# A gated linear attention kernel: even and odd PSUM columns of the first two score rounds share one pick, and two steps move in the order

### Which function is being tuned?

```python
for t in range(S):                                   # S = 768, D = 48
    state = alpha[:, :, t, :, None] * state + np.einsum('bhd,bhe->bhde', k[:, :, t], v[:, :, t])
    y[:, :, t] = np.einsum('bhd,bhde->bhe', q[:, :, t], state)
```

### What was edited?

Round 0 and round 1A of one pair now run back to back, after round 4. Round 0 writes the even columns of a chunk's 64 and round 1A the odd ones (a stride of two elements in PSUM), and a single predicated copy of 768 elements a partition, with a mask of 64 columns, replaces two picks of 384. Round 1B, with its own pick, moves behind round 5 of the other pair. The key transposes then stand between rounds 1B and 2, the outer products between rounds 2 and 3, and round 3 directly ahead of `intra`. On VectorE the pick of round 1B and level 2 come after level 6, and the first queries of the next pair go between levels 2 and 3. Semaphore counts follow.

```diff
     s = np.arange(C)[:, None]
+    t = np.arange(C)[None]
     n = np.arange(HALF)[None]
-    cols = [s == 2 * n, s // 2 == n]
+    cols = [(s <= t) & (s // 2 == t // 2)]
     for L in (2, 4, 8, 16):
         cols.append(s // L == 2 * (n // L))
     one = np.concatenate(cols, axis=1).astype(np.int32)
     return np.ascontiguousarray(np.concatenate([one, one], axis=0))
 
 
-MASK_W = 6 * HALF
+MASK_W = C + 4 * HALF
...
-        R0_AT, R1A_AT, R1B_AT, R2_AT = (0, 0), (0, 0), (0, 1), (0, 0)
+        R1B_AT, R2_AT = (0, 0), (0, 0)
...
                 sp.wait_ge(k_early, 3 * E + 1)
-                sp.wait_ge(q_early, 4 * E + 1)
+                sp.wait_ge(q_first, 2 * E + 1)
                 load_rows(al, alpha, N, al_ld)
                 sp.wait_ge(k_odd, E + 1)
-                sp.wait_ge(r_early, 5 * E + 2)
+                sp.wait_ge(r_early, 4 * E + 1)
                 load_rows(kr, k, N, k_ld)
-                sp.wait_ge(q_early, 4 * E + 2)
+                sp.wait_ge(q_first, 2 * E + 2)
                 load_rows(qr, q, N, q_ld)
...
-            def round0(i):
+            def pair_round(keys, queries, odd):
+
+                for cp in range(CC):
+                    for p in range(2):
+                        for h in range(2):
+                            c = 2 * cp + p
+                            dst = ps[p * C:p * C + C, h, cp * C:cp * C + C].rearrange("s (n two) -> s n two", two=2)
+                            mm = pe.matmul(dst[:, :, odd], keys[h * HB:h * HB + D, c * C:c * C + C], halves(queries, h, c, 1)[:, :, odd, 0],
+                                           start=True, stop=True)
+                return mm
+
+            def round1(i, par):
 
                 pe.wait_ge(k_ld, 32 * i + 32)
                 pe.wait_ge(q_ld, 32 * i + 32)
-                later(pe, p_early, 4 * i)
-                score_round(R0_AT, kr, qr, 1, 0, r_early)
-
-            def round1(i, par):
-
+                later(pe, p_early, 3 * i)
+                pair_round(kr, qr, 0)
                 pe.wait_ge(k_early, 3 * i + 1)
                 pe.wait_ge(k_odd, i + 1)
-                pe.wait_ge(p_early, 4 * i + 1)
-                score_round(R1A_AT, K[par], qr, 1, 1, r_early)
-                pe.wait_ge(q_early, 4 * i + 2)
+                pair_round(K[par], qr, 1).then_inc(r_early, 1)
+
+            def round1b(i, par):
+
+                pe.wait_ge(q_first, 2 * i + 2)
+                pe.wait_ge(p_early, 3 * i + 1)
                 score_round(R1B_AT, K[par], Q[par], 2, 1, r_early)
 
             def round2(i, par):
 
                 pe.wait_ge(k_early, 3 * i + 2)
-                pe.wait_ge(q_early, 4 * i + 3)
-                pe.wait_ge(p_early, 4 * i + 3)
+                pe.wait_ge(q_early, 2 * i + 1)
+                pe.wait_ge(p_early, 3 * i + 2)
                 score_round(R2_AT, K[par], Q[par], 4, 1, r_early)
...
-            def body(j, par, has_p=True, has_l=True, has_n=True):
-
-                L, E, N = j, j + 1, j + 2
+            def body(j, par, has_p=True, has_l=True):
+
+                L, E = j, j + 1
                 if has_l:
                     round4(L, par)
                 round1(E, 1 - par)
@@ -468,14 +481,13 @@
                     inter(j - 1)
                 if has_l:
                     round5(L, par)
+                round1b(E, 1 - par)
+                if has_l:
+                    keys_back(L, par)
                 round2(E, 1 - par)
                 if has_l:
-                    keys_back(L, par)
+                    outer_products(L)
                 round3(E, 1 - par)
-                if has_l:
-                    outer_products(L)
-                if has_n:
-                    round0(N)
                 if has_l:
                     intra(L, par)
...
-            def diagonal(i, par):
+            def pick1(i, par):
 
                 later(dve, intra_mm, i - 1)
-                dve.wait_ge(r_early, 5 * i + 1)
-                pick(R0_AT, 0, sc[par], 1, 0, p_early)
-
-            def pick1(i, par):
-
-                dve.wait_ge(p_early, 4 * i + 1)
-                dve.wait_ge(r_early, 5 * i + 3)
-                pick(R1A_AT, 1, sc[par], 1, 1, p_early)
-                dve.wait_ge(p_early, 4 * i + 2)
-                pick(R1B_AT, 2, sc[par], 2, 1, p_early)
+                dve.wait_ge(r_early, 4 * i + 1)
+                nc.vector.copy_predicated(sc[par][:].rearrange("p h c t -> p h (c t)"),
+                                          mask_sb[:, 0:C].unsqueeze(1).unsqueeze(1).to_broadcast([P, 2, CC, C]),
+                                          ps[:, 0:2, 0:CC * C]).then_inc(p_early, 1)
+
+            def pick1b(i, par):
+
+                dve.wait_ge(p_early, 3 * i + 1)
+                dve.wait_ge(r_early, 4 * i + 2)
+                pick(R1B_AT, 0, sc[par], 2, 1, p_early)
...
-                if has_e:
-                    diagonal(E, 1 - par)
                 if has_l:
                     pick4(L, par)
                     level5(L, par)
                 if has_e:
                     pick1(E, 1 - par)
-                    level2(E, 1 - par)
                 if has_l:
                     level6(L, par)
                 if has_e:
+                    pick1b(E, 1 - par)
+                    level2(E, 1 - par)
+                if has_n:
+                    first_queries(N, par)
+                if has_e:
                     level3(E, 1 - par)
                     pick2(E, 1 - par)
-                if has_n:
-                    first_queries(N, par)
```

More of the change, by code:

```diff
@@ L211, in build @@
         k_odd, k_early, k_late = sem("k_odd"), sem("k_early"), sem("k_late")
+        q_first = sem("q_first")
         q_early, q_late, qf_even = sem("q_early"), sem("q_late"), sem("qf_even")
@@ L387, in round3 @@
                 pe.wait_ge(k_early, 3 * i + 3)
-                pe.wait_ge(q_early, 4 * i + 4)
+                pe.wait_ge(q_early, 2 * i + 2)
                 later(pe, p_last, 2 * i)
@@ L508, in logits_back @@
                 mm.then_inc(l_mm, 1)
-            round0(0)
             body(-1, 1, has_p=False, has_l=False)
@@ L516, in _ @@
                 body(2 * m + 3, 1)
-            body(NP - 2, 0, has_n=False)
+            body(NP - 2, 0)
             round4(NP - 1, 1)
@@ L878, in pick @@
                 dst = sc_[:].rearrange("p h c (b two l) -> p (h c) b two l", two=2, l=L)[:, :, :, odd, :]
-                data = score_slot(*at)
-                m = mask_sb[:, n * HALF:n * HALF + HALF].rearrange("p (b l) -> p b l", l=L).unsqueeze(1).to_broadcast([P, NC, HALF // L, L])
-                nc.vector.copy_predicated(dst, m, data).then_inc(done, 1)
+                m = mask_sb[:, C + n * HALF:C + n * HALF + HALF].rearrange("p (b l) -> p b l", l=L).unsqueeze(1).to_broadcast([P, NC, HALF // L, L])
+                nc.vector.copy_predicated(dst, m, score_slot(*at)).then_inc(done, 1)
             def totals_of(i, par):
@@ L898, in first_queries @@
                 later(dve, q_late, 3 * i - 3)
-                mul(split(Q[par], 1)[:, :, 0, 0], split(qr, 1)[:, :, 0, 0], split(al, 1)[:, :, 0, 0]).then_inc(q_early, 1)
+                mul(split(Q[par], 1)[:, :, 0, 0], split(qr, 1)[:, :, 0, 0], split(al, 1)[:, :, 0, 0]).then_inc(q_first, 1)
                 dve.wait_ge(totals, TOTALS * i + 1)
-                mul(split(Q[par], 1)[:, :, 1, 0], split(qr, 1)[:, :, 1, 0], T[par][0][:]).then_inc(q_early, 1)
+                mul(split(Q[par], 1)[:, :, 1, 0], split(qr, 1)[:, :, 1, 0], T[par][0][:]).then_inc(q_first, 1)
             def first_keys(i, par):
@@ L930, in level2 @@
                 block_scale(K[par], K[par], T[par][0], 2, 0).then_inc(k_early, 1)
-                dve.wait_ge(q_early, 4 * i + 2)
+                dve.wait_ge(q_first, 2 * i + 2)
                 block_scale(Q[par], Q[par], T[par][0], 2, 1).then_inc(q_early, 1)
@@ L937, in level3 @@
                 dve.wait_ge(k_early, 3 * i + 2)
-                dve.wait_ge(r_early, 5 * i + 4)
+                dve.wait_ge(r_early, 4 * i + 3)
                 block_scale(K[par], K[par], T[par][1], 4, 0).then_inc(k_early, 1)
-                dve.wait_ge(q_early, 4 * i + 3)
+                dve.wait_ge(q_early, 2 * i + 1)
                 block_scale(Q[par], Q[par], T[par][1], 4, 1).then_inc(q_early, 1)
             def pick2(i, par):
-                dve.wait_ge(p_early, 4 * i + 3)
-                dve.wait_ge(r_early, 5 * i + 4)
-                pick(R2_AT, 3, sc[par], 4, 1, p_early)
+                dve.wait_ge(p_early, 3 * i + 2)
+                dve.wait_ge(r_early, 4 * i + 3)
+                pick(R2_AT, 1, sc[par], 4, 1, p_early)
             def pick3(i, par):
-                dve.wait_ge(p_early, 4 * i + 4)
-                dve.wait_ge(r_early, 5 * i + 5)
-                pick(R3_AT, 4, sc[par], 8, 1, p_late)
+                dve.wait_ge(p_early, 3 * i + 3)
+                dve.wait_ge(r_early, 4 * i + 4)
+                pick(R3_AT, 2, sc[par], 8, 1, p_late)
             def level4(i, par):
@@ L959, in level4 @@
```

(8 more changed lines are left out.)

### What did one profiled run look like?

The page is one execution under the profiler, slowest core; times in us unless marked ns, Lnnn a source line. Parts: engine busy times, 40 slices in busy tenths (PEclk is TensorE's granted clock), DMA queues, the critical chain, the costliest instruction groups (busy, mean ns, idle before and its releaser), DMA issues.

```text
span 574.7 us, 21752 instructions
## 1 busy us (share of the span) xinstructions
PE 517.0 (90%) x9380; PEld 470.4 (82%) x9380; DVE 410.8 (71%) x703; ACT 227.8 (40%) x445; POOL 48.9 (9%) x98
## 2 busy tenths in 40 slices
PE   2698998989989999997869879999999999999996
PEld 2688887878978888886733349999999999999996
DVE  6778787767778777775454359977787687777773
ACT  1123333332333333323631256654454554544541
POOL 1202222210222221010000000000000000000000
PEclk9999997555555555555799998999999999999999
DMA  5424444452334545330699960010010010100101
GB/s 135 119 73 107 113 123 124 122 121 69 92 91 120 122 124 111 87 109 17 231 376 373 399 241 2 1 45 12 1 55 0 0 55 0 56 0 0 55 1 55
DMA packets 50051, 56.54 MB, mean 98 GB/s; under 512 B 28336, under 2 KB 41904, under 8 KB 49584
## 3 DMA queue, kind: packets, MB, share of 16 engines
q1 hardware_dynamic: 49968, 55.29, 32.2%
HBM read 50.56 MB, written 4.72 MB: 96 GB/s over the span
## 4 chain that ended last, share of the span: by engine, by line
PE 77%; issue 13%; DVE 4%; DMA 4%; ACT 1%; SPq 0%; POOLq 0%; DVEq 0%; POOL 0%; ACTq 0%
PE ps L357 23%; PE ps L644 12%; PE ps L645 12%; PE ps L646 12%; PE ps L627 4%; PE ps L413 4%; PE ps L443 3%; DMA wo_sb<-in_moe_w_out 3%; PE ps L424 3%; PE ps L457 2%; PE ps L568 2%; DVE sc L881 2%; PE ps L552 1%; DVE Q L861 1%; DMA kr<-in_k 1%
## 5 line engine op out<-in xcount | busy, mean ns | idle before, releaser
L357 PE MATMUL ps<-Q,K 48*64 48x32 f32 (+1 forms) x3840 | 112.3, 279 | 22.4 <-DVE Q L861 11.2
L644 PE MATMUL ps<-whi,ghi 128*128 128x384 f32 x384 | 129.7, 338 | 2.2 <-DVE glo L1157 2.2
L357 PEld LDWEIGHTS ps<-Q,K 48*64 48x64 f32 (+1 forms) x3840 | 103.5, 204 | 32.3 <-DVE K L861 16.2
L645 PE MATMUL ps<-wlo,ghi 128*128 128x384 f32 x384 | 129.7, 338 | 0.0
L646 PE MATMUL ps<-whi,glo 128*128 128x384 f32 x384 | 129.1, 336 | 0.0
L881 DVE COPY_PREDICATED sc<-mask_sb,ps 128x384 f32<-128x384 int32 x96 | 75.8, 791 | 45.2 <-PE ps L357 38.0
L818 ACT ACTIVATE e_sb<-ps 128x512 f32<-128x512 f32 x96 | 57.5, 600 | 90.2 <-PE ps L627 90.2
L644 PEld LDWEIGHTS ps<-whi,ghi 128*128 128x128 f32 x384 | 72.5, 189 | 3.6 <-issue 3.4
L645 PEld LDWEIGHTS ps<-wlo,ghi 128*128 128x128 f32 x384 | 72.5, 189 | 3.6
L646 PEld LDWEIGHTS ps<-whi,glo 128*128 128x128 f32 x384 | 72.6, 189 | 0.0
L1145 DVE SCALAR_TENSOR_TENSOR g_sb<-ps,e_sb 128x512 f32<-128x512 f32 x96 | 66.4, 692 | 3.3
(11 more groups left out here) (114 smaller groups left out, 556.9 us busy)
## 6 DMA issues: line engine op xcount, KB each, us to landing
w1a<-in_moe_w SPq DMA_DIRECT2D x16, 512.0 KB, 4.9
al<-in_alpha SPq DMA_DIRECT2D x32, 144.0 KB, 3.3
qr<-in_q SPq DMA_DIRECT2D x32, 144.0 KB, 3.6
kr<-in_k SPq DMA_DIRECT2D x32, 144.0 KB, 3.2
v_sb<-in_v SPq DMA_DIRECT2D x64, 72.0 KB, 2.8
w2a<-in_moe_w SPq DMA_DIRECT2D x4, 1152.0 KB, 12.9
w2b<-in_moe_w SPq DMA_DIRECT2D x3, 1536.0 KB, 16.6
out_y<-o_sb SPq DMA_DIRECT2D x6, 768.0 KB, 3.5
```

Of the source, the lines that this page charges most:

```text
L357: mm = pe.matmul(ps[p * C:p * C + m, bank + h, slot * RW + cp * HALF:slot * RW + cp * HALF + HALF], keys[h * HB:h * HB + D, c * C:c * C + ...
L644: pe.matmul(ps[:, a, 0:DM], g_h, whi[:, f, :], start=(f == 0), stop=False)
L645: pe.matmul(ps[:, a, 0:DM], g_h, wlo[:, f, :], start=False, stop=False)
```

### How fast was the old version?

| | before |
|---|---|
| time, median of 3 runs | 578.9 us (572.55 to 579.53) |
| profiled execution: its time, its span | 576.91 us, 574.7 us |
| TensorE busy | 517.0 us (90%), 9380 matmuls |
| VectorE busy | 410.8 us (71%) |
| score matmuls, line 357 | 112.3 us (3840) and 27.1 us (768) |
| picks, line 881 | 75.8 us (96), mean 791 ns |
| chain that ended last | TensorE 77%, issue 13%, VectorE 4%, DMA 4% |

### What was predicted before the run?

TensorE was taken to set the attention's pace, blocks of 48 matmuls at about 1.5 us each. Breaks netting 0.5 us a pair, about +8 us over 15 bodies, less some, gave 585 us, range 573 to 597.

### Faster or slower?

Change in run time: +1.6%.

The changed kernel took 586.15 us (median of 4 runs, 582.04 to 589.68) against 577.43 us for the kernel before (4 runs, 572.55 to 579.53): a ratio of 1.0165, with a 95% interval of 1.0113 to 1.0218. It is slower, and clear of noise. Ratios and their intervals are taken from fast runs alone, so they differ a little from the quotients of the medians.

What follows compares the result with a forecast made beforehand.

Steps and rivals of the forecast that it cites:

- The break ahead of round 4: TensorE, between `intra` and round 4: pick 3 and two scalings, 1.8 us, against `intra`'s 1.53 us; new break of 0.3 us.
- The break ahead of round 2: TensorE, between rounds 1B and 2: only the transposes (1.54 us) remain as cover; break becomes about 0.6 us, more if level 6 delays.
- The old break: TensorE before round 2 in the kernel before: 0.38 us lost waiting for level 2 to scale the queries, behind two picks.
- The sum: Net TensorE breaks per pair: 0.6 + 0.3 - 0.38 = 0.5 us; about +8 us over 15 bodies, less some.
- The way to not slower: Old breaks before round 2 average 0.9 us or more; the shorter chain wins back about 0.4 us a pair, ending at 573 us.
- The pick saved is worth nothing to the end: VectorE: one copy of 768 replaces two of 384, saving another pick, but VectorE has slack, so no gain in the end.

### Why was the prediction right?

The forecast was 585 us, slightly slower, by two breaks on TensorE; the kernel took 586.15 us, 1.0165 of before (1.0113 to 1.0218). The main cause is the new order of the blocks, which gives TensorE two breaks in each body (the stretch in which it handles one pair); the pairing of even and odd columns by itself costs nothing. Runs on one chip show it: with the pairing alone, in the old order, the kernel took 573.3 us, 7.8 us less than the kernel before (581.1 us). With the new order and only round 0 put back between `intra` and round 4 it took 580.2 us. With the full new order, and only the first queries of the next pair put back, it took 586.2 us. So 5.9 us hang on what stands ahead of round 4 (measured by moving that block alone, apart from the first queries), and the other 6.9 us on the remaining differences, among them round 1B behind round 5 and the place in PSUM to which round 1B writes; these were not taken apart further. That the break ahead of round 2 is the greater part of them is read from the traces and was not tested by itself.

- *The break ahead of round 4* was forecast at 0.3 us, from the pick of round 3, two scalings and the handovers against the `intra` block. It is 0.39 us in the trace, the same in nearly every body. Fifteen times that is 5.9 us. Putting round 0 there again gave back 5.9 us by the medians and about 8 us by the ratios to the kernel before (1.0120 and 0.9975), so that the two agree to the tenth is chance.
- *The break ahead of round 2* was forecast at 0.6 us, more if level 6 (VectorE's scaling for the other pair, now ahead of the pick of round 1B) delays it. Over 13 bodies it adds up to 10.4 us, 0.80 us each: 0.60 to 0.63 us in five of them, 0.83 to 1.06 us in eight. The 0.6 us is thus the least that the chain on VectorE leaves, a pick of 1.0 us and two scalings of 0.58 and 0.54 us behind round 1B, with only the transposes (1.54 us) to cover it. Level 6 is a small part of the rest: with its query half moved away, and round 0 put back ahead of round 4, the pick waited for round 1B itself in every body, yet the breaks only fell from 10.1 to 9.2 us in 13 bodies, 0.71 us each, and the time did not move (579.1 against 580.2 us). Slow scalings are another part: the longest break there, 1.14 us, is in a body in which level 2's two scalings took 0.78 and 0.86 us.
- *The old break* ahead of round 2 was put at 0.38 us from one body. In the kernel before, TensorE's rounds waited 4.1 + 0.6 + 0.5 = 5.2 us for VectorE over 13 bodies, 0.40 us each. Counted one by one on the timeline, the breaks ahead of round 2 come to 5.6 us, 0.43 us each (three, the one of 0.38 us among them, are labelled "issue"). The one body chosen was near the average by luck: four bodies had 0.90 to 1.05 us, one 0.63 us, three 0.23 to 0.38 us and five none. In each of those five TensorE had stood still for 0.86 to 1.52 us, for no engine that the profile names, between round 1B and the end of round 2, and so VectorE had caught up.
- *The sum* was 0.5 us a pair; the bodies grew by 0.67 us. The two breaks account for 0.39 + 0.80 - 0.40 = 0.79 us. Against that, other stalls which the profile ties to no engine shrank by about 0.28 us a body (13.6 us in 13 bodies before; 15.1 us after, of which 13 times 0.39 us are the break ahead of round 4). The 0.16 us that are left aren't assigned. That the time came within 1.2 us of the forecast is in part chance: the forecast was 6 us above the 578.9 us then known, and the kernel came out 8.7 us above 577.43 us.
- *The way to not slower* put the time at 573 us if the old breaks averaged 0.9 us. That sum doesn't hold: 0.6 + 0.3 - 0.9 is nothing gained or lost, and winning 0.4 us a pair takes old breaks of 1.3 us. They were 0.43 us.
- *The pick saved is worth nothing to the end*, the forecast said, since VectorE has slack there. In the new order that held: VectorE was busy 18.5 us less and the kernel was slower. In the old order the kernel with the pairing took 0.9875 of before, and its rounds waited 0.5 us for VectorE instead of 5.2 us, as one pick instead of two then stands between round 1B and level 2. That the shorter wait is what made it faster is argued and not shown, since stalls put to no engine grew in its trace (20.7 us against 13.6 us in 13 bodies).
- *The load of the queries*, which the profile's chain after the change names for 8% of the span, isn't a cause. With the step that needs it moved behind everything that the rounds wait for, the time stayed at 586.2 us.

Some scalings on VectorE took longer than their usual 0.55 us. In one body of the kernel with both moves (round 0 put back, and the query half of level 6 behind level 2) level 6's scaling of the keys ran beside a GpSimd multiplication of 0.83 us and took 1.15 us. The Trainium skill's page "SBUF — State Buffer" (section "SBUF: two separate sides") says that VectorE and GpSimd share a pair of ports which one instruction holds to its end, also for a VectorE operation with two inputs in SBUF against a GpSimd operation that reads SBUF. The trace agrees as far as it goes: the next two scalings of the same size, with GpSimd's work ended or ending, took 0.58 and 0.55 us. That slow scaling didn't cost time there, as the pick behind it waited 0.25 us longer for TensorE.

### What carries over to other kernels?

When an in-order engine sets the pace, a reorder is costed by pairs: for each block, the chain on the other engines that it waits for, against the work that now stands between the block that starts this chain and the block itself. A shorter chain gains nothing if the order takes away more cover than the chain lost. Try the merge and the reorder apart: here the merge alone was worth 7.8 us and the whole package cost 8.7 us (5.1 us in the later runs, with the first queries put back).

### What did the runs show of the hardware that was not expected?

The granted clock does not tell how fast these small matmuls run. Three rounds in a row in the kernel before (pieces of its chain of waits), first at a granted clock of 1.00 (2.4 GHz), then at 0.50 (1.2 GHz):

```profile
54.64 4.00 PE ps L357 x138
...
153.30 4.02 PE ps L357 x135
```

They take the same 4.0 us, 1.3 us a round. The changed kernel shows 1.00 through the whole attention, and its rounds take 1.28 us too (150.89 to 152.17 us in the body shown), so its higher granted clock (0.991 on average against 0.834) gave it nothing. At 1.00 there are also a few us in which rounds follow each other after 0.7 us, in the kernel before from about 86 to 92 us and in the kernel with the pairing alone from about 100 to 107 us and 114 to 119 us; first one row of the former, then two of the latter:

```profile
86.88 0.88 PE L357 MATMUL ps<-Q,K 48*64 48x32 f32 x48
```

```profile
116.54 0.90 PE L359 MATMUL ps<-Q,K 48*64 48x32 f32 x48
117.22 0.91 PE L371 MATMUL ps<-qr,K 48*64 48x32 f32 x48
```

The changed kernel's trace has no such stretch. The body of the kernel before that holds it took 15.1 us, against 16.6 us on average for the other eleven, so by an estimate from these two up to 1.5 of the 8.0 us between the traces may be this and not the order. The verdicts don't hang on it as far as the recorded clock tells runs apart: among the later runs with an average granted clock of 0.98 or more, the kernel before has a median of 581.3 us (8 runs), the new order with the first queries put back 586.2 us (10 runs), and the pairing alone 574.5 us (3 runs).

At one recorded level rounds thus take 1.3 us or 0.7 us, and what sets that apart stays open. The Trainium skill's page "TensorE: Matmul & The Clock Gate" (section "Seeing it yourself") warns that the recorded clock events have been seen to be unreliable; the rows here are a case where they can't be taken at their word.
